# Experts' tail of a fused attention, softplus MLP and mixture-of-experts kernel: a two-expert first series, PE code in order of use, closing writes moved to GpSimd

### What is the reference?

```python
attn_out = _attn_ref(q, k, v)                 # block-causal attention, blocks of 64
x = attn_out.transpose(0, 2, 1, 3).reshape(B * S, H * D)
h = x @ w_in                                  # 512 -> 2048
x = (np.maximum(h, 0) + np.log1p(np.exp(-np.abs(h)))) @ w_out
do_compute = x @ w_skip > 0                   # only these tokens go to an expert
xc = x[do_compute]
logits = xc @ w_gate
e_idx = np.argmax(logits, axis=1)
gate_w = softmax(logits)[chosen]
for e in range(E):
    mask = e_idx == e
    y[mask] = gate_w[mask, None] * (np.maximum(xc[mask] @ w1[e], 0.0) @ w2[e])
out = x.copy()
out[do_compute] = xc + y
```

### Which lines change?

The first series takes two experts at most (`EARLY = 2`; a memset clears the other counts), and SyncE's loop over early weights is cut to two. PE's nested `early_series` (code for places 1, 2 and 3) becomes the code of place 1 alone, and the block for "no early tile" is moved ahead of the early tiles. Of the eight closing writes GpSimd issues five (two before), SyncE three (four before), ScalarE none (two before). The first row load of the later series has a semaphore of its own, and VectorE's first copy waits for that load alone.

```diff
--- before.py
+++ after.py
@@ -648,6 +648,7 @@
 
 
 
+    EARLY = 2
     EACH = N + ROUND
     MOST = (SLOTS, N // ROUND + E - 1)
     assert SLOTS * ROUND <= N - T
@@ -733,7 +734,7 @@
     result = flat[0:ROUND, EF:EF + DM]
 
     with late:
-        names = ("x_loaded", "later_x_loaded", "x_turned", "xT_ready", "hidden_ready", "h_ready", "h_turned", "hT_ready", "x_copied",
+        names = ("x_loaded", "later_first_loaded", "later_x_loaded", "x_turned", "xT_ready", "hidden_ready", "h_ready", "h_turned", "hT_ready", "x_copied",
                  "out_ready", "result_ready", "result_stored", "result_free", "waited")
         c = {n: sem("c_" + n) for n in names}
         w1_loaded = [[sem(f"w1_half_{half}_loaded_{i}") for half in range(2)] for i in range(SLOTS)]
@@ -760,7 +761,7 @@
                 queue.dma_start(x_sorted[bass.ds(entry(engine, FIRST_FREE, e, E * EACH - ROUND), ROUND), :], empty[:])\
                     .then_inc(s[closed], 16)
 
-        CLOSED_BY_SCALAR, CLOSED_BY_POOL = 2, 2
+        CLOSED_BY_POOL = 5
 
         block = late.enter_context(nc.Block())
 
@@ -814,16 +815,15 @@
                 first = entry(sp, FIRST_ROW[0], number, E * EACH)
                 sp.dma_start(early_rows[:, number, :], x_sorted[bass.ds(first, ROUND), :]).then_inc(c["x_loaded"], 16)
 
-            for p in range(SLOTS):
-                done = F // 2 if p < 2 else F
+            for p in range(EARLY):
                 with sp.If(entry(sp, FULL_TILES, p, MOST[0]) > 0):
-                    sp.wait_ge(s["hidden_ready"], LAST + done)
+                    sp.wait_ge(s["hidden_ready"], LAST + F // 2)
                     load_w1(p, w1_loaded)
-                    sp.wait_ge(s["g_used"], LAST + done)
+                    sp.wait_ge(s["g_used"], LAST + F // 2)
                     load_w2(p, w2_loaded)
             store_rows(BLOCKS - 1)
 
-            close(sp, sp, range(CLOSED_BY_SCALAR, E - CLOSED_BY_POOL), "closed")
+            close(sp, sp, range(E - CLOSED_BY_POOL), "closed")
 
 
             sp.wait_ge(s["tally_ready"], 3)
@@ -833,7 +833,7 @@
             for number in range(AHEAD):
                 first = entry(sp, FIRST_ROW[1], number, E * EACH)
                 sp.dma_start(later_rows[:, number, :], x_sorted[bass.ds(first, ROUND), :])\
-                  .then_inc(c["later_x_loaded"], 16)
+                  .then_inc(c["later_x_loaded" if number else "later_first_loaded"], 16)
 
             sp.wait_ge(s["hidden_ready"], F * BLOCKS)
             sp.wait_ge(s["g_used"], F * BLOCKS)
@@ -1117,30 +1117,24 @@
 
             pe.wait_ge(s["hidden_used"], F * BLOCKS)
 
-            def early_series(p):
-
-                count = entry(pe, FULL_TILES, p, MOST[0])
-                with pe.If(count > 0):
-                    begins = entry(pe, FIRST_EARLY, p, MOST[0])
-                    with pe.Fori(0, count) as j:
-                        tile(begins + j, begins + j, p)
-                    if p + 1 < SLOTS:
-                        early_series(p + 1)
-
+
+            with pe.If(of_first < 1):
+                turn_rows(BLOCKS - 1, TILES - 1)
+                router_parts(BLOCKS - 1)
+                router_logits(BLOCKS - 1)
+                ranks(BLOCKS - 1)
+
+                pe.wait_ge(c["xT_ready"], 1)
+                turn_x(1)
             with pe.If(of_first > 0):
                 tile(0, 0, 0, routed=True)
                 with pe.If(of_first > 1):
                     with pe.Fori(1, of_first) as j:
                         tile(j, j, 0)
-                early_series(1)
-            with pe.If(of_first < 1):
-                turn_rows(BLOCKS - 1, TILES - 1)
-                router_parts(BLOCKS - 1)
-                router_logits(BLOCKS - 1)
-                ranks(BLOCKS - 1)
-
-                pe.wait_ge(c["xT_ready"], 1)
-                turn_x(1)
+                of_second = entry(pe, FULL_TILES, 1, MOST[0])
+                with pe.If(of_second > 0):
+                    with pe.Fori(0, of_second) as j:
+                        tile(of_first + j, of_first + j, 1)
 
             pe.wait_ge(s["tally_ready"], 3)
             early_tiles = all_early(pe)
@@ -1253,7 +1247,7 @@
 
             def load_ahead(number, g):
 
-                act.wait_ge(c["later_x_loaded"], 16 * (number + AHEAD))
+                act.wait_ge(c["later_x_loaded"], 16 * (number + 1))
                 act.wait_ge(c["result_ready"], g + 1)
                 act.sem_inc(c["waited"], 1)
                 first = act.value_load(tiles[0:1, bass.ds(FIRST_ROW[1] + AHEAD + number, 1)], min_val=0, max_val=E * EACH)
@@ -1282,7 +1276,6 @@
                 copy_turned(n, 2)
                 copy_parts(n)
             exponents(n)
-            close(act, nc.scalar, range(CLOSED_BY_SCALAR), "closed")
             with act.If(early_tiles > 0):
                 with act.Fori(1, early_tiles) as number:
                     relu(number, 0)
@@ -1305,7 +1298,7 @@
                     copy_hT(tile, 1)
                     copy_xT(turns + number + 1)
                     load_ahead(number, tile)
-            act.wait_ge(c["later_x_loaded"], 16 * (later_tiles + AHEAD))
+            act.wait_ge(c["later_x_loaded"], 16 * (later_tiles + 1))
             act.sem_inc(c["waited"], 1)
 
         @block.vector
@@ -1472,6 +1465,7 @@
                 step.then(nc.vector.tensor_tensor(spread, at_place[:].rearrange("p (v a) b -> p v a b", v=1).to_broadcast([1, 3, E, E]),
                                                   tally.rearrange("p v (a b) -> p v a b", a=1).to_broadcast([1, 3, E, E]), ALU.mult))
                 step.then(nc.vector.tensor_reduce(early[:, 0:3, :].rearrange("p v (e o) -> p v e o", o=1), spread, X, ALU.add))
+                step.then(nc.vector.memset(early[:, 0, EARLY:E], 0.0))
                 first_tiles(early[:, 0, :], early[:, 3, :], early[:, 4, :])
 
                 step.then(nc.vector.tensor_scalar(enough[:], early[:, 4:5, E - 1:E], 2.0, None, ALU.is_ge))
@@ -1556,14 +1550,14 @@
                     finish(2, early_row(2))
 
             turns = turned_early(dve)
-            dve.wait_ge(c["later_x_loaded"], 16 * AHEAD)
+            dve.wait_ge(c["later_first_loaded"], 16)
             copy_x(turns, later_row(0))
             with dve.If(early_tiles > 0):
                 finish(early_tiles - 1, early_row((early_tiles + (SLOTS - 1)) % SLOTS))
             later_tiles = all_later(dve)
             with dve.If(later_tiles > 0):
                 with dve.Fori(0, later_tiles) as number:
-                    dve.wait_ge(c["later_x_loaded"], 16 * (number + 2))
+                    dve.wait_ge(c["later_x_loaded"], 16 * (number + 1))
                     dve.sem_inc(c["waited"], 1)
                     copy_x(turns + number + 1, later_row(number + 1))
                     finish(early_tiles + number, later_row(number))
```

More of the change, by code:

```diff
@@ L1143, in _ @@
                 turn_x(1)
+            with pe.If(of_first > 0):
+                tile(0, 0, 0, routed=True)
+                with pe.If(of_first > 1):
+                    with pe.Fori(1, of_first) as j:
+                        tile(j, j, 0)
+                of_second = entry(pe, FULL_TILES, 1, MOST[0])
+                with pe.If(of_second > 0):
+                    with pe.Fori(0, of_second) as j:
+                        tile(of_first + j, of_first + j, 1)
             pe.wait_ge(s["tally_ready"], 3)
```

### What did one profiled run look like?

The page is one execution under the profiler, slowest core; times in us unless marked ns, Lnnn a source line. Parts: engine busy times, 40 slices in busy tenths (PEclk is TensorE's granted clock), DMA queues, the critical chain, the costliest instruction groups (busy, mean ns, idle before and its releaser), DMA issues.

```text
span 716.1 us, 13197 instructions
## 1 busy us (share of the span) xinstructions
PE 683.1 (95%) x4114; PEld 532.3 (74%) x4114; DVE 430.7 (60%) x1048; ACT 404.4 (56%) x990; POOL 162.5 (23%) x226
## 2 busy tenths in 40 slices
PE   7999999999979999999999999999999999998694
PEld 4565656565568998888988998899888888764352
DVE  5776767676636576567657765776577667723011
ACT  3676767676756556556655666556566655432121
POOL 2867676767620000001001000100020001002011
PEclk9999999999999999999999999999999999999898
DMA  9455755553220000200010010002000100295250
GB/s 203 106 157 135 198 135 150 138 156 104 67 86 1 2 0 4 87 1 10 34 54 2 6 54 34 0 0 85 2 12 0 45 0 3 92 389 157 62 206 25
DMA packets 79473, 53.76 MB, mean 75 GB/s; under 512 B 61192, under 2 KB 64264, under 8 KB 79424
## 3 DMA queue, kind: packets, MB, share of 16 engines
q1 hardware_dynamic: 75872, 50.47, 23.8%
q0 software_dynamic: 1872, 1.59, 0.8%
q10 hardware_dynamic: 1680, 1.08, 0.6%
HBM read 41.18 MB, written 16.28 MB: 80 GB/s over the span
## 4 chain that ended last, share of the span: by engine, by line
PE 62%; DVE 4%; issue 2%; DMA 1%; ACT 1%; ACTq 0%; DVEq 0%; POOL 0%; POOLq 0%
PE hidden L939 9%; PE rows_out L952 9%; PE rows_out L950 9%; PE hidden L941 9%; PE hidden L940 9%; PE rows_out L951 9%; PE hidden L1045 3%; PE rows_out L1062 3%; PE turned_y L977 1%; DMA softplus_done<-x_sorted 1%; DVE log L1335 1%; DVE g L1336 1%; PE rows_out L1054 1%; PE misc L986 1%; DVE series L1332 1%
## 5 line engine op out<-in xcount | busy, mean ns | idle before, releaser
L939 PE MATMUL hidden<-x_parts,w_in_high 128*128 (+1 forms) x384 | 132.4, 345 | 2.3 <-DVEq L1338 2.3
L1162 ACT ACTIVATE mag<-hidden 128x384 f32<-128x384 f32 x96 | 47.1, 491 | 150.7 <-PE hidden L941 150.6
L941 PE MATMUL hidden<-x_parts,w_in_low 128*128 (+1 forms) x384 | 129.4, 337 | 0.0
L940 PE MATMUL hidden<-x_parts,w_in_high 128*128 (+1 forms) x384 | 129.3, 337 | 0.0
L889 POOL DMA_INDIRECT x_sorted<-y,slot x18 | 20.5, 1136 | 416.3 <-DVE slot L1387 412.6
L952 PE MATMUL rows_out<-w_out_high,g_low 128*128 128x512 f32 x288 | 114.1, 396 | 0.0
L950 PE MATMUL rows_out<-w_out_high,g_high 128*128 128x512 f32 x288 | 113.6, 395 | 0.4 <-DVE g_low L1345 0.4
L951 PE MATMUL rows_out<-w_out_low,g_high 128*128 128x512 f32 x288 | 113.4, 394 | 0.0
L939 PEld LDWEIGHTS hidden<-x_parts,w_in_high 128*128 128x128 f32 x384 | 72.1, 188 | 10.4 <-DVEq L1338 3.7
L444 ACT ACTIVATE probs<-scores,neg_max 128x128 f32<-128x128 f32 (+3 forms) x128 | 67.0, 529 | 20.8 <-DVE neg_max L520 16.5
L266 POOL TENSOR_SCALAR probs<-probs,inverse 128x128 f32<-128x128 f32 (+3 forms) x128 | 65.6, 531 | 52.0 <-DVE inverse L541 52.0
(11 more groups left out here) (175 smaller groups left out, 1072.8 us busy)
## 6 DMA issues: line engine op xcount, KB each, us to landing
whole_w<-in_moe_w_dram SPq DMA_DIRECT2D x12, 1024.0 KB, 11.3
x_heads<-x_pair SPq DMA_DIRECT2D x16, 288.0 KB, 2.1
x_raw<-x_heads SPq DMA_DIRECT2D x6, 768.0 KB, 5.6
out_dram<-y SPq DMA_DIRECT2D x6, 768.0 KB
q_nat<-in_q_dram SPq DMA_DIRECT2D x32, 128.0 KB, 2.7
v_nat<-in_v_dram SPq DMA_DIRECT2D x32, 128.0 KB, 2.4
stage<-in_moe_w_in_dram SPq DMA_DIRECT2D x8, 512.0 KB, 3.7
stage<-in_moe_w_out_dram SPq DMA_DIRECT2D x8, 512.0 KB, 3.8
```

The lines of the kernel that those rows point to most:

```text
L939: nc.tensor.matmul(o, win["high"][:, k, cols], high, start=(k == 0), stop=False)
L940: nc.tensor.matmul(o, win["high"][:, k, cols], low, start=False, stop=False)
L941: last = nc.tensor.matmul(o, win["low"][:, k, cols], high, start=False, stop=(k == K - 1))
```

### What were the times without the change?

| | us |
|---|---|
| time before, median of 3 runs (716.7 to 718.56) | 716.71 |
| the profiled execution: its time | 717.81 |
| its span | 716.1 |
| PE busy | 683.1 (95%) |
| DVE busy | 430.7 (60%) |
| ACT busy | 404.4 (56%) |
| POOL busy | 162.5 (23%) |
| from the first expert tile (629.9) to the end of the span | 86.2 |

### Faster or slower?

Change in run time: -0.37%.

The changed kernel takes 714.64 us (median of 11 runs, 712.74 to 715.75), the kernel before 716.71 (11 runs, 715.27 to 718.56). The ratio is 0.9963, with a 95% interval of 0.9949 to 0.9976: faster by 0.37%, where 707.2 us had been forecast.

What follows compares the result with a forecast made beforehand. The prediction took the change to act in the last 90 us, where seven expert tiles follow each other on PE. Savings of 2.1 + 4.6 + 2.8 = 9.5 us gave 707.2 us, range 704.0 to 713.5.

Steps and rivals of the forecast that it cites:

- the moved closing writes: Second and third expert tiles: up to 4.0 us won by ScalarE, less about 1.9 waiting for the output bank; 2.1 saved.
- a shorter stand of PE before the first later tile: After the third tile: PE's 5.80 us stand shrinks to 1.19 because the later code lies right behind; 4.6 us saved.
- the clock in that tile: Tile after the third: it ran at clock 0.73, taking 11.30 us instead of 8.50; 2.8 us of slow clock saved.
- The 4.0: Second tile: without its two closing writes ScalarE is in time for the ReLU; up to 4.0 us go.
- the other term: Third tile: GpSimd's later store of the first tile's result makes PE wait about 1.9 us for the output bank.
- The rate of 0.59: GpSimd, before storing the first tile's result: three more closing writes take about 0.59 us each.
- the other passages between experts stay as they are: Before the last tile: the 1.19 us stand was taken as what a passage still costs, with no change there forecast.
- The strongest rival named: Ahead of the first tile: leaping the empty case costs 5.8 us and 2.8 of clock; 723 us; slower had chance 0.05.

### Why was the prediction wrong?

The forecast was 707.2 us (704.0 to 713.5) with a chance of 0.88 for faster; the kernel takes 714.64 against 716.71. The direction was right, the size was not. The forecast had three gains: 2.1 us from the moved closing writes, 4.6 from a shorter stand of PE before the first later tile, 2.8 from the clock in that tile.

**The main cause of the measured outcome.** The kernel is faster because PE no longer leaps over the code of two unused places between its third and fourth expert tile: the stand there fell from 5.80 to 1.37 us, and the tile after it keeps the full clock (8.8 instead of 11.3 us). With PE's nested code for the places cut to two places in the old kernel, and the first series capped at two experts, the kernel took 714.15 us against 717.88 in the same job, ratio 0.9932; with the changed kernel's whole layout and the old closing writes, 713.13 against 717.91, ratio 0.9931. About half of what that gives is spent again by the moved closing writes: the changed kernel stands at 0.9963.

**Right: the stand and the clock behind it.** 4.6 and 2.8 us were forecast, 4.4 and 2.9 measured (the distance from that tile's start to the next tile's start went from 11.41 to 8.54). The reading of a stand without a visible wait as code that has yet to come is borne out: 64 never executed instructions in front of the expert code changed the time from a ratio of 0.9964 to 0.9922 of the kernel before, 128 of them to 1.0009, and they moved the stands to other places, one into the middle of a run of 24 equal matmuls. The Trainium skill, "Runtime: NRT & Kernel Launch", section "Instruction fetch mechanics", has the mechanism: code is loaded ahead in sequence only, and a leap out of what is loaded stops the engine until a block has come. The trace agrees: two block loads fall around the stand of 5.80 us, and with the leap gone one around the stand of 1.37.

**Wrong: the gain of 2.1 us from the moved closing writes.** It was reckoned as 4.0 us won in the second tile, where ScalarE would be in time, less 1.9 us of waiting in the third, because GpSimd "now issues three writes more, at about 0.59 each" ahead of its first store. The 4.0 came (8.5 us for the second tile instead of 12.5). What failed is the other term, above all for something left out of it: behind its wait PE fell to the lower clock, which cost 1.7 us, and the third tile took 12.9 us instead of 8.5. The wait itself was 2.48 us instead of 1.9. So 2.1 less 0.6 less 1.7 is a loss of 0.2, and the third tile ended at 663.19 against 662.95.

The rate of 0.59 was wrong by more than the wait shows. It was read from two writes in a row; the store started 4.05 us later (652.85 against 648.80) and not 1.8. With the store put ahead of the five writes they went out 1.15 us apart, in the changed kernel the last two 1.65. That the error stayed small in the wait was luck: the store that started later was done sooner after its start (2.81 us instead of 4.64), so VectorE was released 2.2 us later, near the 1.8 reckoned.

Instead of a gain of 2.1 us the moved writes are a cost: with the old distribution put back alone, the changed kernel is 0.33% faster (713.13 us against 715.83, ratios 0.9931 and 0.9964); with the new distribution put alone on the old kernel, it takes 718.81 us against 717.91. With three writes by GpSimd and five by SyncE the changed kernel takes 711.77 us against 717.88 (0.9912). That is no slower than the old distribution, but the intervals overlap, so it isn't settled whether taking the writes off ScalarE is worth anything.

**Wrong: the other passages between experts stay as they are.** The forecast took the stand of 1.19 us before the last tile as the price of a passage to the next expert's code, and left that passage itself alone. But taking code out moved all the code behind it against the borders of the 16 KB blocks. Before the last tile two blocks instead of one now had to come, and the stand grew to 3.20 us. In the kernel before, one of the two had come already at the start of the tile before the last (689.5 us, the tile begins at 689.29); in the changed kernel both come at the end of that tile (689.5 and 692.5, it ends at 690.72). With 64 unused instructions in front it was 1.11 us again, and with nothing but the nest cut and the cap of two experts in the old kernel it had grown too, to 2.82. This is 2.0 us that the sum had not.

**Left out: what follows such a stand in part of the executions.** In the first profiled execution of the changed kernel the last tile kept the full clock, in a second one it did not, and its first 24 matmuls took 4.50 us instead of 2.81. In the timed runs of the result those with a lower mean clock take 1.7 us more on average. Of the eight profiled executions of all kernels here with a stand of 2.4 to 3.8 us before the last tile, five ran slow behind it. The first profile, with a span of 711.4 us against 716.1 of before, 4.7 less, was a lucky one in this respect; take off 1.7 us for the clock and the 1.1 us by which the profiled execution of before was slower than its kernel's median (717.81 against 716.71), and 1.9 are left, near the 2.1 of the medians. Where the clock fell in the timed runs is not on record, so this last step is a reckoning, not shown.

**The sum again**, by the profiled executions: +0.2 instead of -2.1, -4.4 instead of -4.6, -2.9 instead of -2.8, and +2.0 that was not in it: -5.1 instead of -9.5. The last tile begins 5.3 us sooner, and the span keeps 4.7 of it; 0.6 us is lost behind that tile.

The strongest rival named, that the leap over the empty case ahead of the first tile costs a load, did not come about: the first tile began at 630.64 against 630.50. It is no fancy, though: with 192 unused instructions in that block PE stood 3.46 us there, and the kernel was slower than before.

**What stays open.** Why the first two or three closing writes of GpSimd go out at 0.56 to 0.59 us each when they follow the scatter, and the others 1.1 to 1.7 us apart, with nothing shown to wait for; why a block of the same code of PE came in time in the kernel before and made PE stand 2.72 us with the closing writes alone moved; and the 1 to 3 us by which the start of the expert stage varies between executions. Nor was the end of the program touched: from the end of PE's last tile on (707.9 us before, 702.7 after) three more blocks are loaded one after the other in both kernels, the last at 714.0 and 709.0, and the span ends about 2 us behind it. Whether those loads are what ends last was not tested.

### What carries over to other kernels?

Where an engine with much code stands and the profile names no wait, count the instruction loads in that stretch, and take out code that is leapt over; then look at every later passage again, since all the borders have moved, and try some padding of unused instructions (here 32 of them, with three closing writes by GpSimd and five by SyncE, gave 709.23 us against 718.42, but such a setting belongs to this program and these inputs). Before work is given to an idle engine, find the next thing that this engine must do and who waits for it; price the work by as many issues in a row as there will be (1.1 to 1.7 us each here, not the 0.59 of the first two), and a stand of TensorE by the slow clock behind it too (1.7 us here).

### What was not expected of the hardware?

- Instructions that are never executed changed the time of the kernel between 0.987 and 1.003 of the kernel before (0, 32, 64 and 192 of them, with three closing writes by GpSimd and five by SyncE: 711.77, 709.23, 712.55 and 720.72 us, the kernel before taking 717.88 beside the first and 718.42 beside the others).
- A stand of PE can lie in the middle of a row of equal matmuls: 2.89 us after 11 of 24 with 64 unused instructions ahead of them. With 32 instead of 64 the stand moved by about as many instructions, to behind 26 matmuls.
- In the passages between the later tiles, two blocks loaded around a stand go with 2.4 to 5.8 us, one with 1.1 to 1.9. The two loads lie 3 to 4 us apart, and the first can fall before the stand begins. Inside the second tile or just ahead of it, while weights arrive at about 390 GB/s, one block goes with 1.5 to 3.2 us.
- GpSimd issues three closing writes within 1.67 us, and then idles 0.56 to 1.81 us before each further DMA, with nothing shown to wait for. Five writes behind a store go out 1.15 us apart.
- A store of GpSimd that starts 4.05 us later can be done only 2.2 us later: 4.64 us from its start to VectorE's release when it starts at 648.80, in a stretch where the DMA engines move 165 GB/s, and 2.81 us when it starts at 652.85, at 45 GB/s. Whether that traffic is the reason was not tested.
